# A routed-expert kernel: one tile's scaled queries ahead of two scatters, and the setup and first two tiles reordered

**Trace summary.** How to read it: one execution, slowest core, us unless ns; L and a number is a source line. 1 busy time by engine, 2 the same in 40 slices (tenths; PEclk the granted TensorE clock), 3 DMA queues, 4 the chain that set the end, 5 groups by cost and what they waited for, 6 DMA issues and landing times.

```text
span 344.5 us, 6786 instructions
## 1 busy us (share of the span) xinstructions
PE 334.2 (97%) x2562; PEld 304.8 (88%) x2562; DVE 229.3 (67%) x505; ACT 177.6 (52%) x300; POOL 81.7 (24%) x79
## 2 busy tenths in 40 slices
PE   7899999699999999999999999999999999999996
PEld 7788888589989889899899898998999997889986
DVE  6567878667984826818629357277183899999910
ACT  2234666224735535627446357265373887577422
POOL 3645696854771000000000000000220660000000
PEclk9999999899999999999999999999999999999999
DMA  6999995235796693793664936937221450100112
GB/s 194 420 374 355 399 388 204 70 107 201 272 332 236 204 347 122 260 328 126 252 235 125 358 126 231 356 106 267 101 67 48 138 152 36 61 32 30 64 61 91
DMA packets 31676, 67.84 MB, mean 197 GB/s; under 512 B 3409, under 2 KB 3921, under 8 KB 31520
## 3 DMA queue, kind: packets, MB, share of 16 engines
q1 hardware_dynamic: 25760, 56.11, 45.7%
q0 software_dynamic: 2880, 7.14, 6.1%
q10 hardware_dynamic: 3008, 4.22, 3.3%
HBM read 55.08 MB, written 14.68 MB: 203 GB/s over the span
## 4 chain that ended last, share of the span: by engine, by line
PE 76%; DVE 7%; DMA 5%; issue 4%; POOL 4%; ACT 3%; POOLq 0%; SPq 0%; ACTq 0%; DVEq 0%
PE bank L1335 73%; POOL x_slots L567 2%; DMA qkv_sb<-qkv 2%; DVE w_raw L1266 2%; DMA x_slots<-zeros,empty_u 2%; PE bank L1489 2%; DVE w_sp L1230 1%; DMA x_in<-x_slots 1%; ACT w_raw L798 1%; POOL w_sp L534 1%; DVE w_sp L1047 1%; ACT w_raw L800 1%; DVE w_raw L1281 0%; PE bank L1535 0%; DVE h_sp L1142 0%
## 5 line engine op out<-in xcount | busy, mean ns | idle before, releaser
L1335 PE MATMUL bank<-w_sp,h_sp 128*128 128x512 f32 (+1 forms) x480 | 106.8, 381 | 0.4 <-DVE w_raw L1281 0.4
L1335 PEld LDWEIGHTS bank<-w_sp,h_sp 128*128 128x128 f32 x480 | 86.4, 188 | 17.0 <-DVE w_raw L1281 0.6
L1335 PE MATMUL bank<-x_sp,w_sp 128*128 128x256 f32 x768 | 93.6, 284 | 0.0
L1335 PEld LDWEIGHTS bank<-x_sp,w_sp 128*128 128x128 f32 x768 | 93.1, 192 | 0.5
L1047 DVE TENSOR_TENSOR w_sp<-w_raw,w_sp 128x1024 fp32r<-128x1024 f32 x64 | 75.5, 1222 | 10.8 <-ACT w_sp L656 10.4
L656 ACT ACTIVATE w_sp<-w_raw 128x1024 fp32r<-128x1024 f32 x68 | 68.4, 1056 | 13.6 <-PE bank L1335 13.6
L1142 DVE SCALAR_TENSOR_TENSOR h_sp<-bank,h_sp 128x512 fp32r<-128x512 f32 x32 | 22.1, 690 | 56.4 <-ACT h_sp L695 56.4
L695 ACT ACTIVATE h_sp<-bank 128x512 fp32r<-128x512 f32 x32 | 19.1, 597 | 46.5 <-PE bank L1335 46.5
L599 POOL DMA_INDIRECT x_all<-y_slots,early_u x3 | 3.9, 1287 | 143.6 <-DMA y_slots<-y_out 143.0
L1335 PE MATMUL bank<-w_sp 128*128 128x384 f32 x192 | 35.4, 338 | 0.1
L1335 PEld LDWEIGHTS bank<-w_sp 128*128 128x128 f32 x192 | 33.5, 188 | 1.3 <-DVE w_sp L1230 0.8
(11 more groups left out here) (168 smaller groups left out, 383.3 us busy)
## 6 DMA issues: line engine op xcount, KB each, us to landing
w_raw<-w SPq DMA_DIRECT2D x32, 1024.0 KB, 5.1
qkv_sb<-qkv SPq DMA_DIRECT2D x22, 512.0 KB, 8.7
x_in<-x_slots SPq DMA_DIRECT2D x7, 512.0 KB, 6.6
y_slots<-y_out ACTq DMA_DIRECT2D x7, 512.0 KB, 5.4
out<-x_in SPq DMA_DIRECT2D x11, 256.0 KB, 2.0
x_slots<-zeros SPq DMA_DIRECT2D x1, 1024.0 KB, 13.4
w_raw<-w_val SPq DMA_DIRECT2D x1, 1024.0 KB, 5.5
w_raw<-w_out SPq DMA_DIRECT2D x1, 1024.0 KB
```

Source lines behind the costliest of these rows:

```text
L1335: return nc.tensor.matmul(o, lhsT, rhs, start=start, stop=stop, skip_group_check=free)
```

**Timings so far.**

| | before |
|---|---|
| time, median of 3 runs | 346.75 us (344.69 to 347.56) |
| profiled execution: its own time, its span | 346.34 us, 344.5 us |
| TensorE busy in the span | 334.2 us (97%) |
| TensorE busy, 0 to 5 us / 5 to 10 us | 3.82 / 3.46 us |
| TensorE busy, 10 to 18 us / 18 to 54 us | 7.76 / 36.00 us |
| TensorE busy, 54 to 66 us, and its granted clock | 9.13 us, 0.90 |
| TensorE busy, 66 to 81 us, and its granted clock | 14.27 us, 0.97 |
| TensorE busy, 81 to 114 us | 32.68 us |

**Task.**

```python
for b in range(nb):                      # attention, block by block of the sequence
    qb, kb, vb = (q[:, :, sl], k[:, :, sl], v[:, :, sl])
    intra = np.einsum('bhic,bhjc->bhij', qb, kb) * Dmask[None]
    intra = np.einsum('bhij,bhjd->bhid', intra, vb)
    inter = np.einsum('bhid,bhde->bhie', qb * lam_pow[None], kv_state)
    out[:, :, sl] = intra + inter
    kv_state = lam_block[None, :, None, None] * kv_state + np.einsum('bhsd,bhse->bhde', kb_dec, vb)
...
e = fresh_e if (s == 0 or local_gate[b, s] < 0.5) else prev_e      # routing, token by token
out[b, s] = p[e] * (np.maximum(x[b, s] @ w1[e], 0.0) @ w2[e])
...
gate = 1.0 / (1.0 + np.exp(-gate_pre))   # causal convolution over 5 taps of x
return (gate * (x @ w_val) @ w_out).astype(np.float32)
```

**Modification.** On GpSimd scatter 6 moves from before the scaled queries of tile 11 to behind them. On TensorE the first two tiles are written out in a new order, tile 1's scores go to two banks of their own, the second `warm(2)` goes, and the `warm(9)` ahead of `early_rows` becomes `warm(11)`. On VectorE the decay tables come first; the constants of the routing are written by ScalarE. The two small loads of the router's and the convolution's weights move from ScalarE's queue to SyncE's, behind tiles 1 and 3; the router's weights land in a buffer of their own, from which ScalarE copies them. The zeros on chip shrink from 2048 to 512 columns, and stores read them repeatedly.

```diff
--- before.py
+++ after.py
@@ -80,7 +80,8 @@
         decay = sb("decay", [P, 2, PAIRS, P])
         k_decay = sb("k_decay", [P, PAIRS, 2])
         q_decay = sb("q_decay", [P, PAIRS, P])
-        zeros = sb("zeros", [P, UNIT])
+        zeros = sb("zeros", [P, DM])
+        router_sb = sb("router_sb", [P, DT, E + 1])
         no_add = sb("no_add", [P, P])
         w_x = sb("w_x", [P, DT, P + E + 1])
         conv_c = sb("conv_c", [P, DT, TAPS])
@@ -185,6 +186,10 @@
 
             return bank[g % 2 + (6 if sems is first and isinstance(e, int) and e == 0 else 0)]
 
+        def score_bank(t, s):
+
+            return bank[2 + s] if t == 1 else ps_scores[s]
+
         def ps_routed(p):
 
             routed = ps_xT if p == TILES // 2 - 1 else ps_route
@@ -212,6 +217,8 @@
         ident_ok = sem("ident_ok")
         consts_ok = sem("consts_ok")
         decay_ok = sem("decay_ok")
+        cleared_ok = sem("cleared_ok")
+        route_const_ok = sem("route_const_ok")
         q_decay_ok = sem("q_decay_ok")
         zeros_ok = sem("zeros_ok")
         warm_ok = sem("warm_ok")
@@ -387,13 +394,15 @@
             sp.dma_start(lam_all[:, :], lam.rearrange("(a n) -> a n", a=1).broadcast_to([P, H])).then_inc(lam_in, 16)
             load_tile(0)
             load_tile(1)
+            sp.dma_start(router_sb[:, :, :], w_router).then_inc(router_in, 16)
             load_tile(2)
             load_tile(3)
+            sp.dma_start(conv_c[:, :, :], conv_t).then_inc(conv_in, 16)
 
             def clear_slots(n):
                 rows = SLOTS * P * UNIT // (SLOTS * DM)
-                sp.dma_start(x_slots[n * rows:(n + 1) * rows, :].rearrange("(p a) n -> p (a n)", p=P),
-                             zeros[:, :]).then_inc(slots_zero, 16)
+                sp.dma_start(x_slots[n * rows:(n + 1) * rows, :].rearrange("(p a) n -> p a n", p=P),
+                             zeros[:, :].unsqueeze(1).broadcast_to([P, UNIT // DM, DM])).then_inc(slots_zero, 16)
 
             sp.wait_ge(zeros_ok, 1)
             sp.wait_ge(warm_ok, 1)
@@ -494,7 +503,7 @@
                            allow_small_or_imprecise_dtypes=True).then_inc(rows_ok, 1)
             nc.gpsimd.iota(expert_at[:, :], pattern=[[CAP, E]], base=0, channel_multiplier=0,
                            allow_small_or_imprecise_dtypes=True).then_inc(rows_ok, 1)
-            nc.gpsimd.memset(zeros[:, 2 * P:UNIT], 0.0).then_inc(zeros_ok, 1)
+            nc.gpsimd.memset(zeros[:, 2 * P:DM], 0.0).then_inc(zeros_ok, 1)
             pool.wait_ge(decay_ok, 1)
 
             def scale_qk(t, slot, par):
@@ -544,10 +553,8 @@
 
             for t in range(TILES - 1):
                 scale_qk(t + 1, (t + 1) % RING, (t + 1) % 2)
-                if 4 <= t < TILES - 2:
+                if t >= 4:
                     scatter(t - 4)
-                if t == TILES - 3:
-                    scatter(t - 3)
                 if t == TILES - 2:
                     scatter(t - 3)
                     low_late(TILES - 4)
@@ -579,8 +586,8 @@
                 for n in range(0, OVER * CAP, rows):
                     m = min(rows, OVER * CAP - n)
                     for dst in (x_over, y_over):
-                        pool.dma_start(dst[n:n + m, :].rearrange("(p a) n -> p (a n)", p=P),
-                                       zeros[:, 0:m // P * DM]).then_inc(over_zero, 16)
+                        pool.dma_start(dst[n:n + m, :].rearrange("(p a) n -> p a n", p=P),
+                                       zeros[:, :].unsqueeze(1).broadcast_to([P, m // P, DM])).then_inc(over_zero, 16)
                 pool.wait_ge(over_zero, 16 * 2 * -(-OVER * CAP // rows))
                 pool.wait_ge(over_ready, 1)
                 for t in range(TILES):
@@ -623,11 +630,23 @@
 
         @block.scalar
         def _(act):
-            act.dma_start(w_x[:, :, P:P + E + 1], w_router).then_inc(router_in, 16)
-            act.dma_start(conv_c[:, :, :], conv_t).then_inc(conv_in, 16)
             act.wait_ge(ident_ok, 2)
-            nc.scalar.activation(w_x[:, :, 0:P], ident[:, :].unsqueeze(1).broadcast_to([P, DT, P]),
-                                 ACT.Copy).then_inc(w_x_ok, 1)
+            nc.scalar.activation(w_x[:, :, 0:P], ident[:, :].unsqueeze(1).broadcast_to([P, DT, P]), ACT.Copy)
+            act.wait_ge(consts_ok, 5)
+            act.wait_ge(cleared_ok, 1)
+            for b in range(B):
+                own = slice(b * Q, b * Q + E)
+                nc.scalar.activation(route_rhs[own, b, 0:E], ident[own, own], ACT.Copy)
+                nc.scalar.activation(route_rhs[own, b, E:E + 1], iota_col[:, :], ACT.Copy)
+                nc.scalar.activation(route_rhs[2 * Q + b * Q:2 * Q + b * Q + E, b, E:E + 2],
+                                     ones[2 * Q + b * Q:2 * Q + b * Q + E, 0:2], ACT.Copy)
+                nc.scalar.activation(fold[own, :], ident[own, own], ACT.Copy)
+            nc.scalar.activation(fresh_below[0:1, :], ones[0:1, 0:1], ACT.Copy, scale=ALWAYS_FRESH)
+            nc.scalar.activation(iota8_ps, iota8[:, :], ACT.Copy)
+            nc.scalar.activation(ones8_ps, ones[:, 0:E], ACT.Copy)
+            nc.scalar.activation(ones_ps, ones[0:BOTH, :], ACT.Copy).then_inc(route_const_ok, 1)
+            act.wait_ge(router_in, 16)
+            nc.scalar.activation(w_x[:, :, P:P + E + 1], router_sb[:, :, :], ACT.Copy).then_inc(w_x_ok, 2)
 
             def keep_x(t):
                 act.wait_ge(logit_ok, t + 1)
@@ -908,32 +927,26 @@
             nc.vector.memset(pick[:, :, :], 0.0)
             nc.vector.memset(fold[:, :], 0.0)
             nc.vector.memset(other_count[:, :], 0.0)
+            nc.vector.memset(hold[:, :], 0.0)
             nc.vector.memset(member_rank[:, :, :].bitcast(F32), 0.0)
             nc.vector.memset(route_rhs[:, :, :].bitcast(F32), 0.0)
-            link(nc.vector.memset(no_add[:, :], 0.0))
+            nc.vector.memset(no_add[:, :], 0.0).then_inc(cleared_ok, 1)
             dve.wait_ge(lam_in, 16)
-            for s in range(2):
-                r = slice(s * D, (s + 1) * D)
-                last = nc.vector.tensor_copy(lam_pair[r, :], lam_all[r, :].rearrange("p (a s) -> p s a", s=2)[:, s, :])
-            link(last)
             dve.wait_ge(ident_ok, 2)
             for h in range(H):
                 last = nc.vector.tensor_tensor_scan(decay[:, h % 2, h // 2, :], lam_all[:, h:h + 1].broadcast_to([P, P]),
                                                     ident[:, :], 0.0, ALU.mult, ALU.add)
             link(last)
-            dve.wait_ge(consts_ok, 5)
-            nc.vector.tensor_copy(iota8_ps, iota8[:, :])
-            nc.vector.memset(ones8_ps, 1.0)
-            nc.vector.memset(ones_ps, 1.0)
-            nc.vector.memset(fresh_below[0:1, :], ALWAYS_FRESH)
-            for b in range(B):
-                own = slice(b * Q, b * Q + E)
-                nc.vector.tensor_copy(route_rhs[own, b, 0:E], ident[own, own])
-                nc.vector.tensor_copy(route_rhs[own, b, E:E + 1], iota_col[:, :])
-                nc.vector.memset(route_rhs[2 * Q + b * Q:2 * Q + b * Q + E, b, E:E + 2].bitcast(F32), 1.0)
-                nc.vector.tensor_copy(fold[own, :], ident[own, own])
-            link(nc.vector.tensor_copy(k_decay[:, :, :], decay[:, :, :, P - 1:P].rearrange("p s a o -> p a (s o)")))
-            nc.vector.memset(hold[:, :], 0.0).then_inc(decay_ok, 1)
+            nc.vector.tensor_copy(k_decay[:, :, :], decay[:, :, :, P - 1:P].rearrange("p s a o -> p a (s o)")).then_inc(decay_ok, 1)
+
+            for s in range(2):
+                r = slice(s * D, (s + 1) * D)
+                last = nc.vector.tensor_copy(lam_pair[r, :], lam_all[r, :].rearrange("p (a s) -> p s a", s=2)[:, s, :])
+            link(last)
+            for a in range(PAIRS):
+                last = nc.vector.tensor_tensor_scan(q_decay[:, a, :], lam_pair[:, a:a + 1].broadcast_to([P, P]),
+                                                    no_add[:, :], 1.0, ALU.mult, ALU.add)
+            last.then_inc(q_decay_ok, 1)
 
             def mask(t):
                 for s in range(2):
@@ -941,7 +954,7 @@
                     if t >= 2 and s == 0:
                         dve.wait_ge(xT_ok, t - 1)
                     nc.vector.tensor_tensor(scores_sb[:, t % 2, s].rearrange("p a n -> p (a n)"),
-                                            ps_scores[s][:, :], decay[:, s].rearrange("p a n -> p (a n)"),
+                                            score_bank(t, s)[:, :], decay[:, s].rearrange("p a n -> p (a n)"),
                                             ALU.mult).then_inc(masked_ok, 1)
 
             def add_state(t):
@@ -1047,15 +1060,15 @@
                 nc.vector.tensor_tensor(w_sp[:, i, 1, r], w_raw[:, i, r], w_sp[:, i, 0, r].bitcast(F32),
                                         ALU.subtract).then_inc(lo, 1)
 
-            for t in range(TILES):
+            mask(0)
+            add_state(0)
+            mask(1)
+            sum_logits(0)
+            add_state(1)
+            dve.wait_ge(route_const_ok, 1)
```

(39 more changed lines are left out.)

**Effect.** Run time went down by 1.1%.

| | before | after |
|---|---|---|
| time, median (range) | 346.46 us (344.69 to 347.56) | 342.36 us (342.09 to 343.42) |
| ratio to before | | 0.9891, 95% interval 0.9857 to 0.9924 |
| span of the profiled execution | 344.5 us | 340.6 us |
| TensorE busy, 5 to 10 us | 3.46 us | 4.01 us |
| TensorE busy and granted clock, 54 to 66 us before, 50 to 62 us after | 9.13 us, 0.90 | 12.00 us, 1.00 |

The change took 1.09% off the time, 4.1 us; the span shrank by 3.9 us. (The median before differs from the 346.75 us shown ahead because one more execution of that kernel belongs to it.)

The account below looks back on a forecast made before the run. The prediction took TensorE to bound nearly the whole span. It summed 2.6 us at the end of the 12 tiles and 0.7 us at the start to 3.3 us, giving 343.4 us, from 341.8 to 345.2.

Parts of the forecast that it names:

- Step 1: At tile 11, scaled queries would end at about 60.3 us; 2.87 us TensorE idle and over 1 us slow clock vanish, about 4 us.
- Step 2: After tile 11, the next stage waits for the first expert's rows, whose load was issued 3.64 us behind the scaled queries.
- Step 3: First expert's rows: load issued at 65.2 us, 2.4 us earlier; this end gives 2.4 to 2.9 us, taken as 2.6.
- Step 4: Ahead of the first expert's rows, the two added warm passes fit in the slack; no cost counted.
- Step 5: At the start, the removed warm pass gives about 0.5 us and fewer small packets before the first tile perhaps 0.2 us.
- Step 6: At tile 0's scaled keys, released by the load: decays first, constants on ScalarE and own banks free little.
- The feared way to slower times: At tile 0, router's weights landing late hold ScalarE's first copy of x and the logits; with 5 us, about 348.5 us.

**Why the prediction was right.**

The forecast was 343.4 us, a saving of 3.3 us: 2.6 at the end of the 12 tiles and 0.7 at the beginning. Measured were 342.36 us against 346.46 us, a saving of 4.1 us, with 3.9 us in the spans of the two profiled executions.

**The main cause is that one scatter no longer holds up GpSimd ahead of tile 11's scaled queries, so that TensorE is fed there without a wait and the load of the first expert's rows is issued 4.24 us earlier.** Moved alone in the kernel before, the scatter brought 2.9 us (343.07 against 345.96 us, ratio 0.9914); put back alone in the changed kernel, it left 345.72 against 345.96 us (0.9990, 0.9968 to 1.0011). Both parts are needed. With tile 11 fed but the load held back, the kernel took 345.76 us; with the scatter put back, the load was still issued 1.8 us earlier than before, and the time stayed.

**Step 1: the wait of 2.87 us and the low clock behind it go, about 4 us up to the end of the 12 tiles.** Right. Before, TensorE waited 2.87 us at 61.12 us; from 64 to 68 us it was busy throughout at a mean granted clock of 0.62, between its two levels of 1.2 and 2.4 GHz:

```profile
64.00:68.00 4.00, 4.00 (x37) 3.50 (x37) 1.11 (x7) 0.43 (x1) 3.50 (x3) 0.62 0.18 70
```

After, the same matmuls start at 60.08 us with no wait and take 1.09 us instead of 1.97 us, and the routing's matmul behind tile 11 starts at 62.65 instead of 67.45 us: 4.80 us earlier, 3.83 us of it not from the beginning. The Trainium skill, page "TensorE: Matmul & The Clock Gate", Part 1, says that the clock follows how busy the engine has lately been; the trace agrees, 0.62 behind the wait and 1.00 where there was none.

**Step 2: the end of this stage is set by the load of the first expert's rows, not by tile 11.** Right for the changed kernel, and this is the step that kept the forecast from promising 4 us or more here. With tile 11 fed just as in the changed kernel, but two GpSimd operations of 2.5 us together put ahead of the last scatters, the load was issued at 66.85 us instead of 63.34 us, TensorE waited 2.73 us for the rows, and the kernel took 345.76 us: the gain was gone. In the kernel before the two were nearly level: the second half of the rows landed at about 70.8 us (issued at about 67.95 us, 2.8 us to landing), and TensorE, busy without a break since 63.99 us, came to the rows at 71.19 us.

**Step 3: the load comes 2.4 us earlier, the stage ends 2.6 us earlier.** Right in kind, a little short, and near only because misses of opposite sign met. The load was issued 4.24 us earlier, of which 0.97 us came from the beginning, so 3.27 us by the scatter: the scaled queries were ready 0.3 us sooner than forecast, and the last scatter's end stood 1.81 us ahead of the issue, not 2.46 us as before. Then the second half of the rows took 4.0 us from issue to landing instead of 2.8 us. Its issue alone on SyncE's queue took 1.73 us instead of 0.43 us, which is as much as the whole difference. The view of these rows' tile, before and after (shortest, median, longest; the issues in ns):

```profile
L414 SPq DMA_DIRECT2D x_in<-x_slots x2: 328/381/434, 67.6 to 68.0; - x2
DMA to landing us min/median/max: 2.6/2.7/2.8
L423 SPq DMA_DIRECT2D x_in<-x_slots x2: 328/1028/1729, 63.3 to 63.7; - x2
DMA to landing us min/median/max: 3.3/3.6/4.0
```

The transpose behind the rows moved from 72.09 to 68.23 us, so by 3.86 us, and without the 0.97 us by 2.89 us, where 2.6 was forecast. Why the load was issued sooner behind the scatter, and why its second issue took longer, stays open.

**Step 4: the two added passes of zero products (`warm`) fit in the slack.** Right in the changed kernel: the zero products end at 66.79 us and the second half of the rows is waited for at 67.74 us. With the scatter put back they didn't fit: the rows were turned at 70.50 us, straight behind zero products of 2.54 us instead of 2.09 us. The 0.45 us takes back nearly half of what the beginning brings: by its trace that kernel reaches the rows only 0.69 us earlier than the kernel before. Its median gained 0.24 us.

**Step 5: the beginning brings 0.7 us, 0.5 by the removed pass of zero products and 0.2 by the small packets.** The sum was near (0.97 us in these two traces), the two terms were wrong, and that they met is luck. From tile 0's keys and values to tile 2's scores TensorE needs 5.66 us in both kernels (10.23 to 15.89, and 9.26 to 14.92): the removed zeros, about 0.5 us, brought nothing that shows, since in the new order the logits wait for xT (0.23 us) and the rest goes into the other order; no run took the zeros and the order apart. All of the gain lies ahead of this, where the scaled keys start at 8.12 us instead of 9.05 us. With the router's weights again loaded in short pieces, 672 packets on the queue instead of 288, they started at 8.49 us; with the same loads on the same queue in 288 packets at 7.99 us. So by one trace each the packets are worth 0.4 to 0.5 us, and their number counts, not their place. The Trainium skill, page "DMA: Bandwidth & Descriptors", section "Why small descriptors are slow (HBM only)", tells of a fixed overhead for each packet; the runs agree in direction, with 384 packets fewer and 0.5 us.

**Step 6: computing the decays first frees little, since the load released the scaled keys.** Too quick. Before, the decays were ready at 8.76 us and the load at 8.88 us, 0.12 us apart, so neither could gain much alone; with the scatter moved alone, and so the same beginning, the decays came last and the keys started at 8.83 us. With VectorE's old setup in the changed kernel the decays were waited for, but the scaled keys started at 8.27 us, only 0.15 us late: the setup was through at 8.18 us instead of 8.76 us. Most of that is one small copy, which in the kernel before lasted until GpSimd had cleared its zeros (1.58 us instead of 0.30 us). So the smaller clearing, a term that the forecast doesn't have, probably did most of what was needed on VectorE's side; no run changed it alone. What is left of the 0.93 us is not settled, and 0.2 us of it is the spread between traces.

**The feared way to slower times didn't come.** The forecast feared that the router's weights would land late and hold ScalarE. They were copied at 10.74 us, and ScalarE's next work waited for TensorE until 12.11 us, so their landing had over 1 us to spare.

Nothing was given back later: the span is 3.9 us shorter, and the transposes after the rows had already moved by 3.86 us.

**What to carry to other kernels.**

In an engine that works strictly in order, put what the bottleneck engine waits for ahead of an operation that waits for something itself; then look for the next thing that the same queue releases, here a load behind the last scatter, because that sets what the move is worth. Two releasers that arrive nearly together, here 0.12 us apart, must both be moved before either shows. Filler work ahead of a wait is free only while the wait is longer than the filler.

**What the runs showed of the hardware.**

The clock did not answer to the same wait in the same way each time. In the changed kernel TensorE waited 0.40 us for the second half of the rows and the clock stayed at 1.00; with the two small loads back on ScalarE's queue it waited 0.43 us at the same place and the granted clock was 0.62 from 68 to 72 us. Stages of the two kernels (us, busy time of TensorE, weight loads, VectorE, ScalarE and GpSimd, granted clock, DMA share, GB/s), first the kernel after:

```profile
64.00:68.00 4.00, 3.60 (x32) 3.35 (x31) 1.99 (x11) 1.23 (x2) 3.00 (x4) 1.00 0.46 131
68.00:72.00 4.00, 3.28 (x27) 2.99 (x25) 2.99 (x11) 0.00 (x0) 1.88 (x1) 1.00 0.24 39
```

Then the one with the loads on ScalarE's queue:

```profile
64.00:68.00 4.00, 3.57 (x31) 3.32 (x30) 1.85 (x10) 1.23 (x2) 2.99 (x3) 0.95 0.44 131
68.00:72.00 4.00, 3.85 (x22) 3.74 (x20) 1.93 (x7) 0.00 (x0) 1.71 (x1) 0.62 0.28 53
```

From 64 to 68 us TensorE was busy for 3.60 and 3.57 us, and yet one kept its clock. With the router's weights in short pieces it waited 0.41 us there and the clock was 0.57 from 68 to 72 us; with VectorE's old setup 0.23 us, and it stayed at 1.00. The executions of the changed kernel itself show both: 342.09, 342.28 and 342.44 us at a mean clock of 1.000, and 343.42 us at 0.995. With the loads on ScalarE's queue the execution whose trace shows the low clock took 343.56 us, the four others 341.64 to 342.05 us. So behind this short wait 1 to 1.9 us are lost in some executions and nothing in others (in the changed kernel this is inferred, since the trace is of one at 1.000), which is more than most of the single pieces of the new beginning are worth; those had to be read from the traces' own starts. The Trainium skill, page "TensorE: Matmul & The Clock Gate", Part 1, says that the moment at which the clock rises in sustained matmul work varies from run to run; that is about a rise, and what decides the fall behind a wait of 0.4 us no run here shows.
